# First expert's rows of the last three token blocks taken by products with a selection matrix, ahead of the branch

### What does this kernel compute?

```python
attn = softmax(window-128 causal scores + ALiBi) @ v      # B=2, H=8, S=576, D=64
x = attn as [1152 tokens, 512]
logits = x @ w_gate; e = argmax(logits); gate_w = softmax(logits)[e]      # 8 experts
slot = how many earlier tokens chose e; kept if slot < capacity           # capacity 288
h = relu(x_of_expert @ w1[e]); y = h @ w2[e]              # 512 -> 1024 -> 512
out = gate_w * y[e, slot]                                 # zero if not kept
g = out @ w_in; return (g * sigmoid(g)) @ w_out           # 512 -> 2048 -> 512
```

### What does the change do?

The scatters of the last three blocks (7, 8 and 9) are no longer waited for by the first load: it is issued when blocks 0 to 6 have landed, and those three scatters are issued only after it has landed, so that it reads zeros where their rows will be. Those rows come another way. For each of the three blocks GpSimd builds a matrix `sel` of 128 rows by 192 slots, with a one where the row's slot in expert 0 is that column. TensorE multiplies the gated rows with it, in float32, and sums the three blocks and the loaded rows (turned as a product with the identity, no longer as a transpose, so that it can be added) in one bank for each chunk of 128 features. ScalarE and VectorE split the four banks into high and low parts before the branch instead of behind it. Both rounds of `keep_busy` are gone. The slots of block 7 are worked out on VectorE, as those of 8 and 9 were. The load of slots 192 to 287, needed only where an expert is larger than planned, waits for all ten scatters, and the rows of the next expert are loaded after that. The branch for larger experts gets products of its own for those slots; with this input it isn't taken.

```diff
@@ -39,7 +39,7 @@
     NTOK = B * NT
     U = 2 * NTOK
     QUAD = H // 2
-    LAST = NTOK - 2
+    LAST = NTOK - 3
     KC = DM // P
     FC = FF // P
     F2C = F2 // P
...
@@ -167,6 +166,8 @@
     width8, o = at("width8", [P, E], F32, o)
     over8, o = at("over8", [P, E], F32, o)
     over, o = at("over", [P, 1], F32, o)
+    slot_no, o = at("slot_no", [P, FIRST], F32, o)
+    sel, o = at("selection", [P, NTOK - LAST, FIRST], F32, o)
     total, o = at("total", [P, 1], F32, o)
     oo, o = at("oo", [P, NTOK, E], F32, o)
     osum, o = at("osum", [P, NTOK], F32, o)
@@ -208,7 +209,8 @@
         onehot_ready, pos_done, seen_ready = sem("onehot_ready"), sem("pos_done"), sem("seen_ready")
         places_read, pool_step = sem("places_read"), sem("pool_step")
         gate_ready, gated, slot_ready, dve_step = sem("gate_ready"), sem("gated"), sem("slot_ready"), sem("dve_step")
-        last_slots = sem("last_slots")
+        last_slots, sel_ready = sem("last_slots"), sem("sel_ready")
+        rest_turned, rest_high, rest_parts = sem("rest_turned"), sem("rest_high"), sem("rest_parts")
         count_done, routed, plan_ready = sem("count_done"), sem("routed"), sem("plan_ready")
         perm_out, perm_in = sem("perm_out"), sem("perm_in")
         raw_in = [[sem(f"raw_in{s}_{p}") for p in range(PIECES)] for s in range(4)]
@@ -261,6 +263,9 @@
                 return [(slice(1, 2), ROWS[t])]
             return [(slice(0, 2), P)] if ROWS[t] == P else [(slice(0, 1), P), (slice(1, 2), ROWS[t])]
 
+        FIRST_X = (bS[1][1], bO, bX, bS[0][0])
+        REST = slice(FIRST, C)
+
         def offset_of(eng, n):
             return eng.value_load(plan[0:1, 0, bass.ds(n, 1)], min_val=0, max_val=N)
 
@@ -351,14 +356,22 @@
 
             loaded = [0]
 
-            def load_dispatched(e):
+            def load_first_slots(e):
                 src = disp[bass.ds(e * C, C), :].rearrange("(s p) d -> p s d", p=SUB)
                 n = FIRST // SUB
                 sp.dma_start(xd[:, 0:n], src[:, 0:n]).then_inc(xd_in, 16)
+
+            def load_other_slots(e):
+                src = disp[bass.ds(e * C, C), :].rearrange("(s p) d -> p s d", p=SUB)
+                n = FIRST // SUB
                 if loaded[0] > 0:
                     sp.wait_ge(xd_rest, 16 * loaded[0])
                 loaded[0] += 1
                 sp.dma_start(xd[:, n:], src[:, n:]).then_inc(xd_rest, 16)
+
+            def load_dispatched(e):
+                load_first_slots(e)
+                load_other_slots(e)
 
             def empty_slots(e0, n):
 
@@ -383,8 +396,8 @@
                     load_w1(0, 0, range(2 * (t - NT), 2 * (t - NT) + 2))
                 elif t < NT + 4:
                     load_w2(0, 1, range(2 * (t - NT - 2), 2 * (t - NT - 2) + 2))
-            sp.wait_ge(scattered, 16 * NTOK)
-            load_dispatched(0)
+            sp.wait_ge(scattered, 16 * LAST)
+            load_first_slots(0)
             sp.wait_ge(plan_ready, 2)
             expert = [0]
 
@@ -394,7 +407,10 @@
             next_expert()
             sp.wait_ge(xd_in, 16)
             load_w1(expert[1], 2)
+            sp.wait_ge(scattered, 16 * NTOK)
+            load_other_slots(0)
             sp.wait_ge(step_done, KC)
+            sp.wait_ge(rest_turned, KC)
             load_dispatched(expert[1])
             load_w2(expert[1], 3)
 
@@ -459,6 +475,7 @@
             nc.gpsimd.iota(wdesc[:], [[-1, E]], base=E, channel_multiplier=0, allow_small_or_imprecise_dtypes=True)
             nc.gpsimd.iota(tokid[:].rearrange("p (b i) -> p b i", b=B), [[S, B], [P, NT]], base=0, channel_multiplier=1)
             nc.gpsimd.iota(vals[:, 2, :], [[1, E]], base=0, channel_multiplier=0, allow_small_or_imprecise_dtypes=True)
+            nc.gpsimd.iota(slot_no[:], [[1, FIRST]], base=0, channel_multiplier=0, allow_small_or_imprecise_dtypes=True)
             nc.gpsimd.iota(first8[:], [[-1, E]], base=E, channel_multiplier=0, allow_small_or_imprecise_dtypes=True)
             for n in range(E):
                 nc.gpsimd.memset(width8[:, n:n + 1], float(WIDTHS[n]))
@@ -498,27 +515,39 @@
                 settle()
                 nc.gpsimd.tensor_scalar(sloti[0:r, at_t], sbase[0:r, at_t], sdrop[0:r, at_t], float(E * C), ALU.add, ALU.add).then_inc(slot_ready, 1)
 
-            for t in range(NTOK):
-                r = ROWS[t]
-                if t < LAST:
-                    slots(t)
+            def scatter(t):
+                r = ROWS[t]
+                pool.wait_ge(gated, t + 1)
+                nc.gpsimd.indirect_dma_start(disp, bass.IndirectOffsetOnAxis(sloti[0:r, t:t + 1], 0), xg[0:r, t, :], None,
+                                             bounds_check=E * C - 1, oob_is_err=False).then_inc(scattered, 16)
+
+            def select_first(t):
+
+                r = ROWS[t]
+                pool.wait_ge(last_slots, t - LAST + 1)
+                nc.gpsimd.tensor_scalar(sel[0:r, t - LAST, :], slot_no[0:r, :], place[0:r, t:t + 1], sbase[0:r, t:t + 1],
+                                        ALU.subtract, ALU.is_equal).then_inc(sel_ready, 1)
+
+            for t in range(LAST):
+                r = ROWS[t]
+                slots(t)
                 if 1 <= t <= EARLY:
                     pool.wait_ge(seen_ready, t + 2)
                     low_here((t - 1) // PIECES, (t - 1) % PIECES, t)
-                if t < LAST - 1:
-                    pool.wait_ge(gate_ready, t + 1)
-                    nc.gpsimd.tensor_scalar(xg[0:r, t, :], xt[0:r, t % 4, :], gate[0:r, t:t + 1], None, ALU.mult).then_inc(gated, 1)
-                pool.wait_ge(gated, t + 1)
+                pool.wait_ge(gate_ready, t + 1)
+                nc.gpsimd.tensor_scalar(xg[0:r, t, :], xt[0:r, t % 4, :], gate[0:r, t:t + 1], None, ALU.mult).then_inc(gated, 1)
                 if t == 0:
                     pool.wait_ge(zeroed, 16 * (NT - 1))
-                if t < LAST:
-                    pool.wait_ge(slot_ready, t + 1)
-                else:
-                    pool.wait_ge(last_slots, t - LAST + 1)
-                nc.gpsimd.indirect_dma_start(disp, bass.IndirectOffsetOnAxis(sloti[0:r, t:t + 1], 0), xg[0:r, t, :], None,
-                                             bounds_check=E * C - 1, oob_is_err=False).then_inc(scattered, 16)
+                pool.wait_ge(slot_ready, t + 1)
+                scatter(t)
                 if t < EARLY:
                     high_here(t)
+            for t in range(LAST, NTOK):
+                select_first(t)
+
+            pool.wait_ge(xd_in, 16)
+            for t in range(LAST, NTOK):
+                scatter(t)
             pool.wait_ge(plan_ready, 2)
             low_here(1, EARLY - PIECES, EARLY + 1)
 
@@ -684,9 +713,10 @@
                         weight_high(w_slot + p // PIECES, p % PIECES, rounds)
 
             def experts(widths):
-                for c in range(KC):
-                    act.wait_ge(step_done, c + 1)
-                    x_high(c, bank[c], widths[0])
+                if widths is WIDE:
+                    for c in range(KC):
+                        act.wait_ge(rest_turned, c + 1)
+                        nc.scalar.activation(xT[:, c, 0, REST], FIRST_X[c][:, REST], ACT.Copy).then_inc(rest_high, 1)
                 for e in range(E):
                     steps(widths, e)
                     if e == 0:
@@ -726,6 +756,9 @@
                 with act.Fori(1, NB) as tb:
                     mlp_block(tb, False)
 
+            for c in range(KC):
+                act.wait_ge(step_done, c + 1)
+                x_high(c, FIRST_X[c], FIRST)
             act.wait_ge(plan_ready, 2)
             by_excess(act, rest)
 
@@ -899,6 +932,8 @@
             place_found(NTOK - 3)
             sums_inverted(NTOK - 2)
             gate_found(NTOK - 3)
+            slot_base(NTOK - 3)
+            slot_found(NTOK - 3)
             logits_weigh(NTOK - 2, 0)
             logits_weigh(NTOK - 2, 1)
             logits_sum(NTOK - 2)
@@ -1005,14 +1040,19 @@
                         low(t - 1, *order[t - 1], off)
                 low(STEPS - 1, *order[-1], off)
 
+            for c in range(KC):
+                dve.wait_ge(step_done, c + 1)
+                dve.wait_ge(hi_ready, c + 1)
+                x_low(c, FIRST_X[c], FIRST)
             linked = chain[0]
 
             def experts(widths):
                 chain[0] = linked
-                for c in range(KC):
-                    dve.wait_ge(step_done, c + 1)
-                    dve.wait_ge(hi_ready, c + 1)
-                    x_low(c, bank[c], widths[0])
+                if widths is WIDE:
+                    for c in range(KC):
+                        dve.wait_ge(rest_high, c + 1)
+                        nc.vector.tensor_tensor(xT[:, c, 1, REST], FIRST_X[c][:, REST], xT[:, c, 0, REST],
+                                                ALU.subtract).then_inc(rest_parts, 1)
                 output_places()
                 if widths is WIDE:
                     dve.wait_ge(routed, 1)
@@ -1151,6 +1191,12 @@
```

(48 more changed lines are left out.)

### What does the profiler show before the change?

How to read it: one execution, slowest core, us unless ns; L and a number is a source line. 1 busy time by engine, 2 the same in 40 slices (tenths; PEclk the granted TensorE clock), 3 DMA queues, 4 the chain that set the end, 5 groups by cost and what they waited for, 6 DMA issues and landing times.

```text
span 461.7 us, 8345 instructions
## 1 busy us (share of the span) xinstructions
PE 440.1 (95%) x2906; PEld 397.3 (86%) x2906; DVE 225.8 (49%) x729; ACT 220.6 (48%) x549; POOL 238.0 (52%) x171
## 2 busy tenths in 40 slices
PE   5999999879999999999999999999999999999993
PEld 4687778658999999999999999998999988999982
DVE  4478688757584865856755432222322231322230
ACT  4777778633685556665676633222222222221230
POOL 4005888742989999999999996602000002000002
PEclk9999999969999999999999999999999999999998
DMA  9999960138958797797697500001000001000002
GB/s 181 266 284 249 307 200 14 38 116 285 358 203 276 258 287 231 248 299 278 225 296 273 183 0 2 0 2 46 23 0 0 0 0 68 0 0 0 0 0 74
DMA packets 54568, 64.29 MB, mean 139 GB/s; under 512 B 32096, under 2 KB 32096, under 8 KB 54528
## 3 DMA queue, kind: packets, MB, share of 16 engines
q1 hardware_dynamic: 52752, 59.08, 41.6%
q0 software_dynamic: 1776, 4.73, 2.9%
HBM read 54.35 MB, written 9.44 MB: 138 GB/s over the span
## 4 chain that ended last, share of the span: by engine, by line
PE 81%; DVE 8%; ACT 7%; issue 1%; DMA 1%; POOL 0%; SPq 0%; DVEq 0%; POOLq 0%
PE bank L1214 14%; PE bank L1215 14%; PE bank L1216 14%; PE bank L1241 14%; PE bank L1240 6%; PE bank L1081 4%; DVE w_lo L1003 3%; PE bank L1238 3%; PE bank L1098 3%; ACT prob L584 2%; PE bank L1132 2%; PE bank L1120 2%; PE bank L1065 2%; ACT w_hi L614 2%; PE bank L1239 1%
## 5 line engine op out<-in xcount | busy, mean ns | idle before, releaser
L473 POOL TENSOR_TENSOR w_lo<-w_raw,w_hi 128x1024 fp32r<-128x1024 f32 x72 | 179.2, 2521 | 22.4 <-ACT w_hi L614 19.9
L1032 DVE TENSOR_TENSOR g_full<-bank,sigmoid 128x384 f32<-128x384 f32 x48 | 26.8, 558 | 131.7 <-ACT sigmoid L700 131.7
L555 POOL DMA_INDIRECT out_dram<-out_stage,permcol x9 | 8.7, 972 | 150.4 <-ACT out_stage L720 147.1
L700 ACT ACTIVATE sigmoid<-bank 128x384 f32<-128x384 f32 x48 | 23.6, 491 | 125.3 <-PE bank L1216 125.3
L614 ACT ACTIVATE w_hi<-w_raw 128x1024 fp32r<-128x1024 f32 x74 | 77.8, 1053 | 0.0
L968 DVE TENSOR_REDUCE bank<-bank 128x192 f32<-128x384 f32 (+5 forms) x96 | 49.0, 511 | 38.4 <-PE bank L1241 38.3
L1214 PE MATMUL bank<-x_hi,w_hi 128*128 x192 | 65.0, 338 | 0.0
L1216 PE MATMUL bank<-x_hi,w_lo 128*128 x192 | 64.6, 336 | 0.0
L1215 PE MATMUL bank<-x_lo,w_hi 128*128 x192 | 64.4, 336 | 0.0
L1241 PE MATMUL bank<-hidden,w_hi 128*128 128x384 f32 (+5 forms) x224 | 63.0, 351 | 0.0
L1214 PE MATMUL bank<-w_hi,g_hi 128*128 128x512 f32 x144 | 56.8, 395 | 0.8 <-DVE g_lo L1036 0.8
(11 more groups left out here) (142 smaller groups left out, 787.6 us busy)
## 6 DMA issues: line engine op xcount, KB each, us to landing
w_raw<-in_moe_w_dram SPq DMA_DIRECT2D x64, 512.0 KB, 5.7
dispatch_dram<-zeros SPq DMA_DIRECT2D x4, 1152.0 KB, 7.7
w_raw<-in_moe_w_in_dram SPq DMA_DIRECT2D x8, 512.0 KB, 4.8
w_raw<-in_moe_w_out_dram SPq DMA_DIRECT2D x8, 512.0 KB, 7.3
dispatched<-dispatch_dram SPq DMA_DIRECT2D x9, 384.0 KB, 7.9
q_raw<-in_q_dram SPq DMA_DIRECT2D x8, 256.0 KB, 5.3
k_raw<-in_k_dram SPq DMA_DIRECT2D x8, 256.0 KB, 5.7
v_raw<-in_v_dram SPq DMA_DIRECT2D x8, 256.0 KB, 6.4
```

Of the source, the lines that this page charges most:

```text
L473: nc.gpsimd.tensor_tensor(wlo[s][:, sl], raw[s][:, sl], whi[s][:, sl], ALU.subtract).then_inc(pool_lo, 1)
L700: nc.scalar.activation(sig[:, f % 2, :], bank[f % 4][:, 0:TB], ACT.Sigmoid).then_inc(sig_ready, 1)
L1032: nc.vector.tensor_tensor(gf[:, f % 2, :], bank[f % 4][:, 0:TB], sig[:, f % 2, :], ALU.mult).then_inc(gf_ready, 1)
```

### How long did it take before?

| | us |
|---|---|
| median of 3 runs | 463.87 |
| the profiled execution's own time | 463.55 |
| its span | 461.7 |
| TensorE busy | 440.1 (95%) |
| VectorE, ScalarE, GpSimd busy | 225.8, 220.6, 238.0 |

### Faster or slower?

Run time stayed within half a per cent, down by 0.49%.

The changed kernel takes 462.18 us (median of 20 runs, 459.75 to 465.64), the kernel before 464.43 us (20 runs, 462.21 to 467.41). The ratio is 0.9951, with a 95% interval of 0.993 to 0.9972: faster by half a per cent, 2.3 us. The profiled execution took 460.6 us (span 458.8, mean granted clock 0.991), 2.95 us less than the 463.55 of before.

A forecast was written before the change was run, and what follows sets the result against it. TensorE's path between routing and expert 0 was taken to set the end: 463.9 - 5.1 (earlier first product) + 0.5 (next expert's data) + 0.4 (clock) = 459.7 us, 8 in 10 between 457.9 and 462.5.

The forecast's parts named there:

- The gain at expert 0's first product: Between routing and expert 0: the first real product starts at about 102.3 instead of 107.44, 5.1 us saved.
- The float32 work: On TensorE ahead of expert 0: three blocks, turns and counting products take 7.0 us, from about 94.1 to near 101.1.
- the splits and the branch: Behind the float32 products: 1.1 us behind the plan before, bringing the first product from near 101.1 to about 102.3.
- what expert 0's first layer gives back: After expert 0's earlier start: 0.5 us and another 0.4 us are taken off the 5.1 us saved.
- the next expert's data: Behind expert 0's start: 0.5 us lost, as weights start only 3.4 us sooner and rows queue behind three scatters.
- the clock: Between routing and expert 0: new products fill the gap, so it stays mostly full; 0.4 us taken off.

### Why was the prediction wrong in size?

The change takes the scatters of the last three token blocks out of the chain into expert 0, and puts float32 selection products and an earlier load in their place. The direction was right. The gain was forecast as 4.2 us and measured as 2.3 (464.43 to 462.18 us, ratio 0.9951, interval 0.993 to 0.9972). The main cause: expert 0 starts 4.77 us earlier, but the rows of the next expert, which TensorE turns right behind expert 0's first layer, land only 3.2 us earlier; a half clock at the start of that layer costs 1.4 us in the same place, and hides behind the same wait.

- **The gain at expert 0's first product: right, and in part by luck.** I said that it would start at 102.3 instead of 107.44; it starts at 102.67, 4.77 us earlier instead of 5.1. Three misses inside nearly cancel. The float32 work starts 0.4 us later and takes longer (94.48 to 102.75, 8.3 us against 7.0): GpSimd needs 1.0 us for each selection matrix, which makes TensorE wait 0.43 us, and a chunk's two turns and its last selection product take 1.13 us, not 0.9. Against that, the splits and the branch, for which I had 1.2 us, cost nothing: the first real product follows the last selection product at once.
- **The step that failed: what expert 0's first layer gives back.** I took off 0.9 us in all, 0.5 for the next expert's data and 0.4 for the clock. The trace shows 1.6: the first product is 4.77 us earlier, but the turn of the next expert's rows (their transposes on TensorE, at the end of that layer) only 3.16 (116.72 to 113.56). From this turn to the end everything takes 345.0 to 345.2 us in both traces. Each of the two terms was too small by itself: the clock costs 1.4 us, and the rows fall 1.6 us behind the first product (3.2 against 4.77). They lie over each other, so together they are still 1.6.
- **The clock.** I thought that the new products would keep it mostly full. They did so where they ran: in 94 to 96 the granted clock is 1.00 with TensorE busy for 1.52 of 2 us, where before it was 0.83 with 0.66. But it fell to half at about 102.1, behind a stretch of short float32 products, and stayed there until about 105.5, over the first 2.8 us of expert 0. From its first to its last product the first layer took 10.41 us instead of 9.06. With two idle products of 512 columns behind each of the four chunks the clock stayed full and it took 8.98, which shows that 1.4 us are the clock's. The page "TensorE: Matmul & The Clock Gate" of the Trainium skill says in its Part 1 that the clock gate has a half and a full setting and none between, and that what a kernel pays for it varies from run to run; the traces agree, with 0.50 and 1.00 as the only levels (0.53 and 0.62 are windows over an edge), and with a fall during attention in the executions profiled of three further variants.
- **The next expert's rows: the limit that ends last.** Before, the last of them landed at about 116.6, just ahead of their turn at 116.72; after, at 113.4, when TensorE had been ready since 113.3. They moved by 3.2 us, and so did the turn. I had counted the next expert's weights as 3.4 us sooner; they go 2.9 us sooner (104.30 to 101.40), as they now wait for the plan, and the rows are loaded behind them. I had left out a second thing: the next expert is laid out for 200 slots and needs its load of slots 192 and up as well. That load waits for the same load of expert 0, which the change put behind the late scatters and behind the next expert's weights: the late scatters hold it until 105.80, it lands at 110.9 though nothing reads it, and the next expert's goes at 111.03.
- **What shows that this limit stands by itself.** With one idle product for each chunk the clock was full throughout and TensorE ready at 112.8, but it waited 1.05 us for the rows: turn at 113.96, span 459.0 us against 458.8. With the selection products left out (expert 0 then lacks the rows of three blocks) TensorE waited 1.58 us at the turn, which came 0.1 us behind the landing of the rows. With one idle product for each chunk and expert 0's unused slots loaded ahead of the scatters, the wait is gone, and the turn comes 11.25 us behind the issue of the next expert's weights instead of 12.43 (12.16 in the changed kernel). So the half clock and the rows' lateness lie over each other, and removing the first alone brings nothing.
- **Why the unused load took so long.** The load of expert 0's unused slots, issued 4.4 us behind the first of 2 MB of weights, took 5.1 us to land; the next expert's load of the same size, issued when the weights had landed and only the end of the load before it was under way, took 2.4. "DMA: Bandwidth & Descriptors" of the Trainium skill, in "Queues, rings and completion order", says that each DMA engine takes one issuer's descriptors in ring order. The two times agree with it, though they don't tell it apart from a mere sharing of bandwidth.
- **The idle products taken out weren't the gain.** The kernel before with both rounds of them left out has a ratio of 1.0002 (0.9966 to 1.0037): its first real product came 1.43 us earlier, at half clock, and the turn 0.63 us later.
- **Nor is the length of the float32 products what holds the gain down.** The changed kernel without the selection products has a ratio of 0.9959 (0.9919 to 1.0), which alone would leave room for 1.5 us; but in its trace TensorE waited for the rows at the turn, as told above.
- **What stays open.** Of the 1.9 us between the 4.2 forecast and the 2.3 measured, 0.3 are lost at the first product, 0.7 in the first layer (1.6 against 0.9) and 0.2 behind the turn of the profiled pair, which differs by 2.95 us; the medians differ by 2.25, and these last 0.7 us are not explained. Single executions of the changed kernel lie between 459.75 and 465.64 us, the slowest at a mean clock of 0.977, so one pair can differ from the medians by this much; which later stretch it is wasn't looked into. The times of the variants with idle products or the early load don't part from the changed kernel's (0.9887 to 0.9926, with intervals that overlap its own): what is said of them rests on one trace each. No trace shows the early load together with the clock falling at expert 0, so what that load is worth by itself in such an execution isn't shown; from TensorE's readiness at 113.3 it can be 0.3 us at most.

### What carries over to other kernels?

When a start is moved forward, look for the next thing that the following stage waits for, and compute its landing in the new order: a gain at the first product is kept only as far as the next expert's data move with it. A load that this path doesn't read still costs if a load that it does read waits for it. And products that only fill time are a part of the clock: when they are taken out, what replaces them decides at which level the stage behind them starts.

### What did the runs show of the hardware?

- The branch on a loaded value cost TensorE 1.14 us ahead of the first product behind it in the kernel before, and nothing in the changed one, where float32 products were still running when the plan was known (excess computed at 100.00, products until 102.75).
- Four float32 products of 192 columns took 1.54 us (0.39 each), and the two turns by the identity with the last selection product (192 columns, 64 rows) 1.13 us for each chunk.
- GpSimd took 1.00 to 1.08 us for a two-operation instruction on 192 columns, 5.2 to 5.6 ns a column, where its one-operation multiply took 1.59 us for 512 (3.1 ns a column). With 64 rows it took the same 1.00 us as with 128.
- With TensorE busy for 2.00 of 2 us in 100 to 102 the granted clock still fell at about 102.1; with one idle product of 512 columns behind each chunk it was 1.00 in 100 to 110, in the one execution profiled.
